# The last chunk's fourth convolution on TensorE in place of GpSimd, and the gates of two tiles in succession

## The chip, the cores and the metric

The kernel runs on one core of a Trainium2 chip. The metric is the device time of one execution in microseconds (us); of several runs the median is taken. The engines are TensorE (PE: products, and PEld: its weight loads), VectorE (DVE), ScalarE (ACT), GpSimd (POOL) and SyncE (SP), which issues the DMAs.

## The reference

Three layers follow one another on 4 batches of 576 tokens, all in float32:

```
attn_out = _attn_ref(q, k, v)                  # 8 heads of 64, rotary positions, softmax
x = attn_out as rows of 512                    # B*S = 2304 tokens
xn = (x - mu) / sqrt(var + 1e-6) * g_ln
x = x + relu(xn @ w_ch1) @ w_ch2               # 512 -> 2048 -> 512
for k in range(5):
    gate_pre += conv_w[k] * xp[:, k:k + S, :]  # causal convolution over tokens, one weight per feature
gate = 1 / (1 + exp(-gate_pre))
out = (gate * (x @ w_val)) @ w_out
```

## The kernel before

The attention runs over 16 pairs of heads. After it the 2304 tokens are worked on in five chunks, four of 512 tokens and a last one of 256 (`LAST`). Features lie on the partitions (four tiles of 128, index k), tokens along the free dimension. A product at full precision is made of three fp32r products, hi x hi, hi x lo and lo x hi (`products`, L898 to L900), so each operand is split into a rounded part (`x_hi`, made by a ScalarE cast) and the rest (`x_lo`, made by VectorE).

For chunks 0 to 3 the convolution, the gate and the last two layers of one chunk run under the up and down products of the next. The last chunk has nothing behind it, and has an ending of its own. The order of its steps is the list `ENDING`: every engine walks the same list and does what it has a handler for. Its steps, with the lines of before:

- `tail part`: x_hi from the down sums in PSUM (`ps_y`) by ScalarE, L1114, and x_lo by VectorE, L1311, for the four tiles.
- `tail keep`: ScalarE copies the sums to `x_t` in SBUF (L1119, tile names show it as spare), where the convolution reads them with four halo columns ahead. The copies go in the order `KEPT` = 3, 0, 1, 2, and the copy of tile k waits for split k.
- `tail value`: TensorE, 4 x 12 fp32r products into four banks (`tail_bank`: ps_ring0, ps_ring1, ps_h0, ps_h1).
- `tail conv`: for tiles 0, 1 and 2 by VectorE, one product by a scalar (L1325) and four multiply-adds (L1328); for tile 3 (`BY_POOL`) by GpSimd, nine instructions (L725, L728, L730), with `x_tok` as scratch.
- `tail sigmoid`: ScalarE, L1126. `tail gated`: VectorE multiplies the value sums by the gate, L1334. `tail gated part`: x_hi of the result by ScalarE, L1132, x_lo by VectorE, L1339.
- `tail project`: TensorE, for the tiles in the order 0, 1, 3, 2, each 12 fp32r products into `ps_y` as soon as its x_lo is there. Then four copies out of PSUM (L1137 by ScalarE, L1345 by VectorE) and four stores.

Each engine works its own instructions strictly in this order, so VectorE comes to gate 0 only behind convolutions 0 and 1.

Of the kernel before, what the change touches and what calls it, by code (L numbers as in the profile page):

```python
# [9 lines left out]
ALU = mybir.AluOpType  # L10
ACT = mybir.ActivationFunctionType
AX = mybir.AxisListType

P = 128
# [72 lines left out]
KT = DM // P  # L87
FT = FF // P
CONV = 5
# [88 lines left out]


ORDER = (0, 1, 3, 2)  # L180
KEPT = (3, 0, 1, 2)
BY_POOL = 3
ENDING = [("tail part", k) for k in range(KT)] + [("tail keep", k) for k in KEPT] + [("tail value", k) for k in range(KT)]
ENDING += [("tail conv", BY_POOL), ("tail conv", 0), ("tail sigmoid", 0), ("tail conv", 1), ("tail sigmoid", 1)]
for k in (0, 1):
    ENDING += [("tail gated", k), ("tail gated part", k)]
ENDING += [("tail conv", 2), ("tail sigmoid", BY_POOL), ("tail sigmoid", 2), ("tail gated", BY_POOL), ("tail gated part", BY_POOL),
         ("tail gated", 2), ("tail gated part", 2)]
ENDING += [("tail project", n) for n in range(KT)] + [("tail out", d) for d in range(KT)]
LAST_CHUNK = [step for step in CHUNK if step[0] != "keep"] + ENDING  # L190

# [10 lines left out]
def program(nc, qk, v, cos, sin, ident, g_ln, w_ch1, w_ch2, w_val, conv_w, w_out, out):  # L202
# [3 lines left out]
    with ExitStack() as ctx:  # L206
        def sem(name):
            return ctx.enter_context(nc.semaphore(name))
# [6 lines left out]
        x_tok = sb("x_tok", [P, 2, DM])  # L215

        spare = sb("spare", [P, KT * CH + KT * (HALO + CH)])
        gate = spare[:, 0:KT * CH].rearrange("p (k n) -> p k n", k=KT)
        x_t = spare[:, KT * CH:].rearrange("p (k n) -> p k n", k=KT)
        id_swap = sb("ident", [P, 2 * P])  # L220
        id_sb, swap_sb = id_swap[:, 0:P], id_swap[:, P:]
        g_tile = sb("g_ln", [P, KT])
        conv_sb = sb("conv_w", [P, KT, CONV])
        stats = sb("stats", [P, 2, 6])
# [93 lines left out]
        conv_loaded = sem("conv_loaded")  # L318
# [66 lines left out]
        tail_kept = sem("tail_kept")  # L385
        tail_values = sem("tail_values")
        tail_conv = sem("tail_conv")
        tail_pool_conv = sem("tail_pool_conv")
        tail_sigmoid = sem("tail_sigmoid")
        tail_gated = sem("tail_gated")  # L390
        tail_gated_hi = sem("tail_gated_hi")
# [56 lines left out]
        LAST_TURN = tiles_before(CHUNKS)  # L448
        LAST = CHS[CHUNKS - 1]
        tail_bank = ps_ring + ps_h  # L450

        def token_tile(c, t):
            return x_tok[:, t % 2, :] if c else head_tok[t]
# [7 lines left out]
        def run(handlers):  # L461
            for c in range(CHUNKS):
                for kind, n in FIRST_CHUNK if c == 0 else LAST_CHUNK if c == CHUNKS - 1 else CHUNK:
                    if kind in ("next stats", "next scale", "next turn", "next evict"):
                        if c + 1 < CHUNKS and n < NTS[c + 1] and kind[5:] in handlers:
                            handlers[kind[5:]](c + 1, n)
                    elif kind == "residual":
                        if n < NTS[c] and kind in handlers:
                            handlers[kind](c, n)
                    elif kind.startswith("last "):  # L470
                        if c and kind[5:] in handlers:
                            handlers[kind[5:]](c - 1, n)
                    elif kind in handlers:
                        handlers[kind](c, n)
# [179 lines left out]
        def _(pool):  # L654
# [50 lines left out]
                inverse_deviation(0, t)  # L705
            def halo_last(c, k):

                if k == KEPT[0]:
                    pool.wait_ge(conv_step, conv_done(c))
                    pool.tensor_copy(x_t[:, :, 0:HALO], x_t[:, :, CH:]).then_inc(halo_ready, 1)  # L710

            def conv_last(c, k):
                if k != BY_POOL:
                    return
                pool.wait_ge(out_stored, 16 * KT * c)
                pool.wait_ge(tail_kept, KEPT.index(k) + 1)
                pool.wait_ge(halo_ready, c + 1)
                pool.wait_ge(x_turned, LAST_TURN)
                out_ = gate[:, k, 0:LAST]
                term = x_tok[:, 0, 0:LAST]  # L720
                for w in range(CONV):
                    weight = conv_sb[:, k, w:w + 1].broadcast_to([P, LAST])
                    x = x_t[:, k, w:w + LAST]
                    if w == 0:
                        pool.tensor_tensor(out_, x, weight, ALU.mult).then_inc(tail_pool_conv, 1)  # L725
                    else:
                        pool.wait_ge(tail_pool_conv, 2 * w - 1)
                        pool.tensor_tensor(term, x, weight, ALU.mult).then_inc(tail_pool_conv, 1)  # L728
                        pool.wait_ge(tail_pool_conv, 2 * w)
                        pool.tensor_tensor(out_, out_, term, ALU.add).then_inc(tail_pool_conv, 1)  # L730

            run({"stats": inverse_deviation, "keep": halo, "tail keep": halo_last, "tail conv": conv_last})

        @block.tensor
        def _(pe):
# [225 lines left out]
            def value_last(c, k):  # L961
# [9 lines left out]
                if k == KT - 1:  # L971
                    last_one.then_inc(tail_values, 1)

            def project_last(c, n):
                k = ORDER[n]
                if n == 0:
                    pe.wait_ge(tail_kept, KT)
                pe.wait_ge(tail_gated_lo, n + 1)
                for d in range(KT):
                    last_one = products(ps_y[d][:, 0:LAST], [w[:, k, :] for w in last_wo], d,  # L980
                                        x_hi[:, k, 0:LAST], x_lo[:, k, 0:LAST], n == 0, n == KT - 1)
                    if n == KT - 1:
                        last_one.then_inc(tail_projected, 1)

            run({"turn": turn_rows, "residual": residual, "up": up, "down": down, "value": value, "project": project,
                 "tail value": value_last, "tail project": project_last})

        @block.scalar
        def _(act):
# [129 lines left out]
                act.copy(x_t[:, k, HALO:HALO + LAST], ps_y[k][:, 0:LAST]).then_inc(tail_kept, 1)  # L1119

            def sigmoid_last(c, k):
                if k == BY_POOL:
                    act.wait_ge(tail_pool_conv, 2 * CONV - 1)
                else:
                    act.wait_ge(tail_conv, CONV * (k + 1))
                act.activation(gate[:, k, 0:LAST], gate[:, k, 0:LAST], ACT.Sigmoid).then_inc(tail_sigmoid, 1)  # L1126

            def part_gated_last(c, k):
# [16 lines left out]
        def _(dve):  # L1145
# [166 lines left out]
                                  ALU.subtract).then_inc(tail_lo, 1)  # L1312

            def conv_last(c, k):
                if k == BY_POOL:
                    return
                if k == 0:
                    dve.wait_ge(out_stored, 16 * KT * c)
                dve.wait_ge(tail_kept, KEPT.index(k) + 1)
                dve.wait_ge(halo_ready, c + 1)  # L1320
                out_ = gate[:, k, 0:LAST]
                for w in range(CONV):
                    x = x_t[:, k, w:w + LAST]
                    if w == 0:
                        dve.tensor_scalar(out_, x, conv_sb[:, k, 0:1], None, ALU.mult).then_inc(tail_conv, 1)  # L1325
                    else:
                        dve.wait_ge(tail_conv, CONV * k + w)
                        dve.scalar_tensor_tensor(out=out_, in0=x, scalar=conv_sb[:, k, w:w + 1],  # L1328
                                                 in1=out_, op0=ALU.mult, op1=ALU.add).then_inc(tail_conv, 1)
# [53 lines left out]
```

## Time and profile before

| | us |
|---|---|
| three runs | 798.75, 799.05, 799.05 (median 799.05) |
| the profiled execution | 797.57 |
| its span | 795.8 |
| TensorE busy in the span | 772.4 (97%), 5500 records |
| VectorE busy | 410.6 (52%) |
| ScalarE busy | 310.1 (39%) |
| GpSimd busy | 219.4 (28%) |
| mean granted TensorE clock | 0.991 of full |

The span runs from the first to the last instruction of the profiled execution; its time is 1.8 us longer. Busy times of TensorE contain the overlap of pipelined products, so that a row's duration (0.28 us for a product of 256 columns) is longer than the distance to the next one (0.12 us). A plain fp32 product appears as two records, an fp32r one as one.

### The profile page before, as it was taken

The page shows a single profiled execution, that of the slowest core. Times are in us where ns is not written, and L with a number is a line of the kernel's source. Part 1 is how long each engine was busy: PE and PEld are TensorE (multiplying, and loading weights), DVE is VectorE, ACT ScalarE, POOL GpSimd, SP SyncE. Part 2 cuts the span into 40 slices and gives each one's busy share as a digit, 9 for nine tenths or more (in the row PEclk, how much of TensorE's full clock was granted, in tenths as well). Part 3 has the DMA queues.
Part 4 walks back from the last instruction along what each step waited for, and adds up shares of the span by engine and source line. Part 5 has one row for each costly group of instructions (what it writes and reads, how often), then busy time and mean ns, then how long its engine had stood idle before and what let it go on. Part 6 is the DMA issues. An engine that isn't in the chain of part 4 may idle for free.

```text
span 795.8 us, 13746 instructions
## 1 busy us (share of the span) xinstructions
PE 772.4 (97%) x5500; PEld 603.0 (76%) x5500; DVE 410.6 (52%) x751; ACT 310.1 (39%) x676; POOL 219.4 (28%) x130
## 2 busy tenths in 40 slices
PE   8999989999999999999999999999999999999996
PEld 4566666666666688888888888888888888889995
DVE  4777788777778643443623035622046440147216
ACT  3777776777777533233202123112132111132221
POOL 4999878898961000000001000000000010000002
PEclk8999999999999999999999999999999999999998
DMA  8687765577671643264002440020610030400800
GB/s 221 141 222 188 205 174 153 147 186 194 167 202 48 164 159 105 91 226 106 1 1 106 154 110 2 1 100 32 200 39 1 0 107 27 158 1 1 337 34 27
DMA packets 70735, 90.33 MB, mean 114 GB/s; under 512 B 24080, under 2 KB 52624, under 8 KB 67856
## 3 DMA queue, kind: packets, MB, share of 16 engines
q1 hardware_dynamic: 70240, 88.86, 39.0%
q8 instruction: 44, 0.72, 0.4%
q10 hardware_dynamic: 432, 0.59, 0.2%
q14 instruction: 19, 0.16, 0.1%
HBM read 62.53 MB, written 13.63 MB: 96 GB/s over the span
## 4 chain that ended last, share of the span: by engine, by line
PE 90%; DVE 6%; ACT 2%; issue 1%; DMA 1%; POOL 0%; SPq 0%; ACTq 0%; DVEq 0%; POOLq 0%
PE ps_out L825 10%; PE ps_y L899 8%; PE ps_y L898 8%; PE ps_y L900 8%; PE ps_h L899 8%; PE ps_h L898 8%; PE ps_h L900 8%; PE ps_scores L767 6%; PE ps_ring L898 4%; PE ps_ring L899 4%; PE ps_ring L900 4%; PE ps_turn L794 3%; DVE neg_max L1173 2%; PE ps_scores L769 2%; DVE w_lo L1207 1%
## 5 line engine op out<-in xcount | busy, mean ns | idle before, releaser
L1257 DVE SCALAR_TENSOR_TENSOR h_lo<-ps_h,h_hi 128x512 fp32r<-128x512 f32 (+1 forms) x80 | 51.0, 638 | 292.1 <-ACT h_hi L1064 292.1
L1064 ACT ACTIVATE h_hi<-ps_h 128x512 fp32r<-128x512 f32 (+1 forms) x80 | 44.5, 556 | 304.6 <-PE ps_h L900 304.5
L1009 ACT ACTIVATE probs<-ps_scores,neg_max 128x576 f32<-128x576 f32 (+1 forms) x160 | 118.6, 742 | 62.6 <-DVE neg_max L1173 61.1
L1173 DVE TENSOR_REDUCE neg_max<-ps_scores 128x1 f32<-128x576 f32 (+1 forms) x160 | 119.7, 751 | 44.8 <-PE ps_scores L769 36.2
L898 PE MATMUL ps_h<-normed_hi,w_hi 128*128 128x512 f32 (+1 forms) x320 | 119.7, 374 | 0.0
L899 PE MATMUL ps_h<-normed_lo,w_hi 128*128 128x512 f32 (+1 forms) x320 | 119.2, 373 | 0.0
L900 PE MATMUL ps_h<-normed_hi,w_lo 128*128 128x512 f32 (+1 forms) x320 | 119.2, 373 | 0.0
L898 PE MATMUL ps_y<-h_hi,w_hi 128*128 128x512 f32 (+1 forms) x320 | 118.9, 371 | 0.0
L900 PE MATMUL ps_y<-h_hi,w_lo 128*128 128x512 f32 (+1 forms) x320 | 118.3, 370 | 0.0
L899 PE MATMUL ps_y<-h_lo,w_hi 128*128 128x512 f32 (+1 forms) x320 | 118.3, 370 | 0.0
L689 POOL TENSOR_TENSOR rstd<-moments,eps 128x1 f32<-128x1 f32 x18 | 4.3, 240 | 401.4 <-DVE moments L1221 400.2
L767 PE MATMUL ps_scores<-moved 64*128 64x288 f32 (+1 forms) x420 | 90.0, 320 | 3.9 <-ACT probs L1009 3.9
L769 PE MATMUL ps_scores<-parts 64*128 64x288 f32 (+1 forms) x420 | 90.0, 320 | 0.0
L767 PEld LDWEIGHTS ps_scores<-moved 64*128 64x128 f32 (+1 forms) x420 | 57.1, 175 | 34.0 <-ACT probs L1009 17.3
L825 PE MATMUL ps_out<-pt,v_main 128*64 128x288 f32 x512 | 79.5, 421 | 1.1 <-ACT o_t L1022 0.6
L900 PEld LDWEIGHTS ps_h<-normed_hi,w_lo 128*128 128x128 f32 x320 | 60.2, 188 | 11.6
L899 PEld LDWEIGHTS ps_h<-normed_lo,w_hi 128*128 128x128 f32 x320 | 60.3, 188 | 11.3
L898 PEld LDWEIGHTS ps_h<-normed_hi,w_hi 128*128 128x128 f32 x320 | 60.3, 188 | 11.1
L898 PEld LDWEIGHTS ps_y<-h_hi,w_hi 128*128 128x128 f32 x320 | 60.4, 189 | 10.5
L899 PEld LDWEIGHTS ps_y<-h_lo,w_hi 128*128 128x128 f32 x320 | 60.4, 189 | 10.5
L900 PEld LDWEIGHTS ps_y<-h_hi,w_lo 128*128 128x128 f32 x320 | 60.4, 189 | 10.3
L769 PEld LDWEIGHTS ps_scores<-parts 64*128 64x128 f32 (+1 forms) x420 | 57.1, 175 | 0.0
(147 smaller groups left out, 1356.2 us busy)
## 6 DMA issues: line engine op xcount, KB each, us to landing
moved<-parts SPq DMA_DIRECT2D x28, 432.0 KB, 5.7
raw<-in_qk SPq DMA_DIRECT2D x15, 576.0 KB, 6.9
swapped<-in_qk SPq DMA_DIRECT2D x60, 144.0 KB, 5.3
spare<-in_w_ch SPq DMA_DIRECT2D x15, 512.0 KB, 3.8
v_main<-in_v SPq DMA_DIRECT2D x32, 128.0 KB, 2.4
x_scratch<-tokens SPq DMA_DIRECT2D x16, 256.0 KB, 2.4
wx_hi<-wo_hi_scratch SPq DMA_DIRECT2D x4, 1024.0 KB, 4.7
wx_lo<-wo_lo_scratch SPq DMA_DIRECT2D x4, 1024.0 KB, 8.4
```

The source lines that it names most:

```text
L767: pe.matmul(ps_scores[h][0:rows, 0, 0:NC], moved[par][across, a, start:start + rows], moved[par][across, b, S:], start=opens, stop=closes)
L769: last_one = pe.matmul(ps_scores[h][0:rows, 1, 0:NC], parts[par][native, a, start:start + rows], parts[par][native, b, S + NC:], start=ope ...
L794: last_low = pe.transpose(ps_turn[LOW][:, (n - 1) * TAIL:n * TAIL], p[low, keys[n - 1]:keys[n - 1] + P], id_sb[low, low])
L825: last_one = pe.matmul(ps_out[h * D:(h + 1) * D, 0:NC], lhs, pt[:, block_, cols], start=(n == 0), stop=(n == FULL))
L898: pe.matmul(out_, w_hi, hi, start=opens, stop=False)
L899: pe.matmul(out_, w_hi, lo, start=False, stop=False)
L900: return pe.matmul(out_, w_lo, hi, start=False, stop=closes)
L1009: act.activation(p[0:rows, h, :].rearrange("p (c n) -> p c n", c=2), ps_scores[h][0:rows, :, 0:NC], ACT.Exp, bias=neg_max[0:rows, par, t, ...
L1064: act.activation(h_hi[:, f % 2, 0:CHS[c]], ps_h[f % 2][:, 0:CHS[c]], ACT.Relu).then_inc(h_hi_ready, 1)
L1173: dve.tensor_reduce(neg_max[0:rows, pair % 2, t, h:h + 1], ps_scores[h][0:rows, :, 0:NC], AX.XY, ALU.max, negate=True).then_inc(max_ready, 1)
L1207: dve.scalar_tensor_tensor(out=lo[:, half, :], in0=like(first_places[n], hi)[:, half, :], scalar=g_tile[:, k + half:k + half + 1], in1=hi[ ...
L1257: dve.scalar_tensor_tensor(out=h_lo[:, f % 2, 0:CHS[c]], in0=ps_h[f % 2][:, 0:CHS[c]], scalar=0.0, in1=h_hi[:, f % 2, 0:CHS[c]].bitcast(F3 ...
```

## The change

TensorE makes the convolution of tile 3. A convolution with one weight per feature is a product with a diagonal matrix per tap: GpSimd multiplies the identity by the tap's weights (five 128x128 tiles in `x_tok`, L718 of the changed kernel), as soon as the last chunk's rows are turned, and TensorE adds five plain fp32 products of the tap tiles with shifted columns of `x_t` in the unused half of the bank ps_h1 (L970). ScalarE takes sigmoid 3 from there. GpSimd does no convolution any more. The keep copies go in the order 0, 1, 2, 3. VectorE does the gates of tiles 0 and 1 in succession, then their low parts; likewise for tiles 3 and 2.

```diff
--- before.py
+++ after.py
@@ -178,14 +178,13 @@
 
 
 ORDER = (0, 1, 3, 2)
-KEPT = (3, 0, 1, 2)
-BY_POOL = 3
-ENDING = [("tail part", k) for k in range(KT)] + [("tail keep", k) for k in KEPT] + [("tail value", k) for k in range(KT)]
-ENDING += [("tail conv", BY_POOL), ("tail conv", 0), ("tail sigmoid", 0), ("tail conv", 1), ("tail sigmoid", 1)]
-for k in (0, 1):
-    ENDING += [("tail gated", k), ("tail gated part", k)]
-ENDING += [("tail conv", 2), ("tail sigmoid", BY_POOL), ("tail sigmoid", 2), ("tail gated", BY_POOL), ("tail gated part", BY_POOL),
-         ("tail gated", 2), ("tail gated part", 2)]
+BY_PE = 3
+ENDING = [("tail taps", 0)] + [("tail part", k) for k in range(KT)] + [("tail keep", k) for k in range(KT)]
+ENDING += [("tail value", k) for k in range(KT)] + [("tail conv", BY_PE), ("tail conv", 0), ("tail sigmoid", 0), ("tail conv", 1),
+                                                     ("tail sigmoid", 1), ("tail gated", 0), ("tail gated", 1),
+                                                     ("tail gated part", 0), ("tail gated part", 1), ("tail conv", 2),
+                                                     ("tail sigmoid", BY_PE), ("tail sigmoid", 2), ("tail gated", BY_PE),
+                                                     ("tail gated", 2), ("tail gated part", BY_PE), ("tail gated part", 2)]
 ENDING += [("tail project", n) for n in range(KT)] + [("tail out", d) for d in range(KT)]
 LAST_CHUNK = [step for step in CHUNK if step[0] != "keep"] + ENDING
 
@@ -385,7 +384,8 @@
         tail_kept = sem("tail_kept")
         tail_values = sem("tail_values")
         tail_conv = sem("tail_conv")
-        tail_pool_conv = sem("tail_pool_conv")
+        taps_ready = sem("taps_ready")
+        tail_pe_conv = sem("tail_pe_conv")
         tail_sigmoid = sem("tail_sigmoid")
         tail_gated = sem("tail_gated")
         tail_gated_hi = sem("tail_gated_hi")
@@ -448,6 +448,8 @@
         LAST_TURN = tiles_before(CHUNKS)
         LAST = CHS[CHUNKS - 1]
         tail_bank = ps_ring + ps_h
+        taps = x_tok[:, :, :].rearrange("p a n -> p (a n)")[:, 0:CONV * P].rearrange("p (w n) -> p w n", w=CONV)
+        pe_conv = tail_bank[BY_PE][:, LAST:2 * LAST]
 
         def token_tile(c, t):
             return x_tok[:, t % 2, :] if c else head_tok[t]
@@ -705,31 +707,18 @@
                 inverse_deviation(0, t)
             def halo_last(c, k):
 
-                if k == KEPT[0]:
+                if k == 0:
                     pool.wait_ge(conv_step, conv_done(c))
                     pool.tensor_copy(x_t[:, :, 0:HALO], x_t[:, :, CH:]).then_inc(halo_ready, 1)
 
-            def conv_last(c, k):
-                if k != BY_POOL:
-                    return
-                pool.wait_ge(out_stored, 16 * KT * c)
-                pool.wait_ge(tail_kept, KEPT.index(k) + 1)
-                pool.wait_ge(halo_ready, c + 1)
+            def diagonal_taps(c, _):
                 pool.wait_ge(x_turned, LAST_TURN)
-                out_ = gate[:, k, 0:LAST]
-                term = x_tok[:, 0, 0:LAST]
+                pool.wait_ge(conv_loaded, 16)
                 for w in range(CONV):
-                    weight = conv_sb[:, k, w:w + 1].broadcast_to([P, LAST])
-                    x = x_t[:, k, w:w + LAST]
-                    if w == 0:
-                        pool.tensor_tensor(out_, x, weight, ALU.mult).then_inc(tail_pool_conv, 1)
-                    else:
-                        pool.wait_ge(tail_pool_conv, 2 * w - 1)
-                        pool.tensor_tensor(term, x, weight, ALU.mult).then_inc(tail_pool_conv, 1)
-                        pool.wait_ge(tail_pool_conv, 2 * w)
-                        pool.tensor_tensor(out_, out_, term, ALU.add).then_inc(tail_pool_conv, 1)
-
-            run({"stats": inverse_deviation, "keep": halo, "tail keep": halo_last, "tail conv": conv_last})
+                    pool.tensor_tensor(taps[:, w, :], id_sb, conv_sb[:, BY_PE, w:w + 1].broadcast_to([P, P]),
+                                       ALU.mult).then_inc(taps_ready, 1)
+
+            run({"stats": inverse_deviation, "keep": halo, "tail keep": halo_last, "tail taps": diagonal_taps})
 
         @block.tensor
         def _(pe):
@@ -971,6 +960,16 @@
                 if k == KT - 1:
                     last_one.then_inc(tail_values, 1)
 
+            def conv_last(c, k):
+                if k != BY_PE:
+                    return
+                pe.wait_ge(taps_ready, CONV)
+                pe.wait_ge(tail_kept, k + 1)
+                pe.wait_ge(halo_ready, c + 1)
+                for w in range(CONV):
+                    last_one = pe.matmul(pe_conv, taps[:, w, :], x_t[:, k, w:w + LAST], start=(w == 0), stop=(w == CONV - 1))
+                last_one.then_inc(tail_pe_conv, 1)
+
             def project_last(c, n):
                 k = ORDER[n]
                 if n == 0:
@@ -983,7 +982,7 @@
                         last_one.then_inc(tail_projected, 1)
 
             run({"turn": turn_rows, "residual": residual, "up": up, "down": down, "value": value, "project": project,
-                 "tail value": value_last, "tail project": project_last})
+                 "tail value": value_last, "tail conv": conv_last, "tail project": project_last})
 
         @block.scalar
         def _(act):
@@ -1119,10 +1118,12 @@
                 act.copy(x_t[:, k, HALO:HALO + LAST], ps_y[k][:, 0:LAST]).then_inc(tail_kept, 1)
 
             def sigmoid_last(c, k):
-                if k == BY_POOL:
-                    act.wait_ge(tail_pool_conv, 2 * CONV - 1)
-                else:
-                    act.wait_ge(tail_conv, CONV * (k + 1))
+                if k == BY_PE:
+                    act.wait_ge(tail_pe_conv, 1)
+                    act.wait_ge(out_stored, 16 * KT * c)
+                    act.activation(gate[:, k, 0:LAST], pe_conv, ACT.Sigmoid).then_inc(tail_sigmoid, 1)
+                    return
+                act.wait_ge(tail_conv, CONV * (k + 1))
                 act.activation(gate[:, k, 0:LAST], gate[:, k, 0:LAST], ACT.Sigmoid).then_inc(tail_sigmoid, 1)
 
             def part_gated_last(c, k):
@@ -1312,11 +1313,11 @@
                                   ALU.subtract).then_inc(tail_lo, 1)
 
             def conv_last(c, k):
-                if k == BY_POOL:
+                if k == BY_PE:
                     return
                 if k == 0:
                     dve.wait_ge(out_stored, 16 * KT * c)
-                dve.wait_ge(tail_kept, KEPT.index(k) + 1)
+                dve.wait_ge(tail_kept, k + 1)
                 dve.wait_ge(halo_ready, c + 1)
                 out_ = gate[:, k, 0:LAST]
                 for w in range(CONV):
```

On VectorE, from the first convolution to the last low part, before (`spare` is the gate tile or x_t, ps_ring0, ps_ring1, ps_h1 and ps_h0 are the value sums of tiles 0, 1, 3 and 2):

```order
L1325 TENSOR_SCALAR spare<-spare,conv_w 128x256 [waits halo_ready,tail_kept]
L1328 SCALAR_TENSOR_TENSOR spare<-spare,conv_w 128x256 [waits tail_conv] x4
L1334 TENSOR_TENSOR spare<-ps_ring0,spare 128x256 [waits tail_sigmoid,tail_values]
L1339 TENSOR_TENSOR x_lo<-spare,x_hi 128x256 [waits tail_gated_hi]
L1334 TENSOR_TENSOR spare<-ps_ring1,spare 128x256 [waits tail_sigmoid,tail_values]
L1339 TENSOR_TENSOR x_lo<-spare,x_hi 128x256 [waits tail_gated_hi]
L1325 TENSOR_SCALAR spare<-spare,conv_w 128x256 [waits halo_ready,tail_kept]
L1328 SCALAR_TENSOR_TENSOR spare<-spare,conv_w 128x256 [waits tail_conv] x4
L1334 TENSOR_TENSOR spare<-ps_h1,spare 128x256 [waits tail_sigmoid,tail_values]
L1339 TENSOR_TENSOR x_lo<-spare,x_hi 128x256 [waits tail_gated_hi]
L1334 TENSOR_TENSOR spare<-ps_h0,spare 128x256 [waits tail_sigmoid,tail_values]
L1339 TENSOR_TENSOR x_lo<-spare,x_hi 128x256 [waits tail_gated_hi]
```

and of the change:

```order
L1326 TENSOR_SCALAR spare<-spare,conv_w 128x256 [waits halo_ready,tail_kept]
L1329 SCALAR_TENSOR_TENSOR spare<-spare,conv_w 128x256 [waits tail_conv] x4
L1335 TENSOR_TENSOR spare<-ps_ring0,spare 128x256 [waits tail_sigmoid,tail_values]
L1335 TENSOR_TENSOR spare<-ps_ring1,spare 128x256 [waits tail_sigmoid,tail_values]
L1340 TENSOR_TENSOR x_lo<-spare,x_hi 128x256 [waits tail_gated_hi] x2
L1326 TENSOR_SCALAR spare<-spare,conv_w 128x256 [waits halo_ready,tail_kept]
L1329 SCALAR_TENSOR_TENSOR spare<-spare,conv_w 128x256 [waits tail_conv] x4
L1335 TENSOR_TENSOR spare<-ps_h1,spare 128x256 [waits tail_sigmoid,tail_values]
L1335 TENSOR_TENSOR spare<-ps_h0,spare 128x256 [waits tail_sigmoid,tail_values]
L1340 TENSOR_TENSOR x_lo<-spare,x_hi 128x256 [waits tail_gated_hi] x2
```

The second gate moved ahead of the first low part, in both pairs; the convolutions stand where they stood.

On TensorE, at the seam between the value products and the projection, before:

```order
L898 MATMUL ps_h1<-x_hi,w2_hi 128x256
L899 MATMUL ps_h1<-x_lo,w2_hi 128x256
L900 MATMUL ps_h1<-x_hi,w2_lo 128x256
L898 MATMUL ps_y0<-x_hi,w2_hi 128x256 [waits tail_gated_lo,tail_kept]
L899 MATMUL ps_y0<-x_lo,w2_hi 128x256
```

and of the change (`x_tok` holds the taps, `spare` is x_t):

```order
L887 MATMUL ps_h1<-x_hi,w2_hi 128x256
L888 MATMUL ps_h1<-x_lo,w2_hi 128x256
L889 MATMUL ps_h1<-x_hi,w2_lo 128x256
L970 MATMUL ps_h1<-spare,x_tok 128x256 [waits halo_ready,tail_kept,taps_ready]
L970 MATMUL ps_h1<-spare,x_tok 128x256 x4
L887 MATMUL ps_y0<-x_hi,w2_hi 128x256 [waits tail_gated_lo,tail_kept]
L888 MATMUL ps_y0<-x_lo,w2_hi 128x256
```

Five products stand between the last value product and the first of the projection, with a wait for the taps, the keep copies and the halo.

## Rows read from the trace of the kernel before

**Rows 1.** The page, chain that ended last, by engine.
```profile
PE 90%; DVE 6%; ACT 2%; issue 1%; DMA 1%; POOL 0%; SPq 0%; ACTq 0%; DVEq 0%; POOLq 0%
```

**Rows 2.** Stretches: start:end, its us, busy us per engine (instructions), granted clock, DMA.
```profile
772.50:779.60 7.10, 7.09 (x58) 6.78 (x57) 5.65 (x10) 3.04 (x9) 4.13 (x6) 1.00 0.01 2
779.60:783.20 3.60, 0.00 (x0) 0.00 (x0) 3.46 (x6) 0.33 (x2) 2.23 (x4) 1.00 0.00 0
783.20:784.20 1.00, 0.00 (x0) 0.00 (x0) 0.53 (x2) 0.44 (x2) 0.00 (x0) 0.50 0.00 0
784.20:789.90 5.70, 5.66 (x26) 5.69 (x27) 4.14 (x11) 1.87 (x5) 0.00 (x0) 0.50 0.00 1
```

**Rows 3.** Timeline of TensorE: start, us, instruction, [idle before <- what ended it].
```profile
779.32 0.28 PE L900 MATMUL ps_h<-x_hi,w_lo 128*128 128x256 f32 x1
784.24 0.55 PE L898 MATMUL ps_y<-x_hi,w_hi 128*128 128x256 f32 x1 [4.64 <-DVE x_lo L1339]
...
790.08 0.28 PE L898 MATMUL ps_y<-x_hi,w_hi 128*128 128x256 f32 x1
...
792.47 0.28 PE L900 MATMUL ps_y<-x_hi,w_lo 128*128 128x256 f32 x1
```

**Rows 4.** Timeline of VectorE in the ending; a row's us are of all its xN.
```profile
773.03 1.50 DVE L1311 TENSOR_TENSOR x_lo<-ps_y,x_hi 128x256 fp32r<-128x256 f32 x4 [1.36 <-ACT x_hi L1114]
775.31 0.53 DVE L1325 TENSOR_SCALAR spare<-spare,conv_w 128x256 f32<-128x256 f32 x1 [0.77 <-ACT spare L1119]
775.88 3.30 DVE L1328 SCALAR_TENSOR_TENSOR spare<-spare,conv_w 128x256 f32<-128x256 f32 x4
779.10 0.70 DVE L1325 TENSOR_SCALAR spare<-spare,conv_w 128x256 f32<-128x256 f32 x1
...
782.78 0.42 DVE L1334 TENSOR_TENSOR spare<-ps_ring,spare 128x256 f32<-128x256 f32 x1
783.67 0.43 DVE L1339 TENSOR_TENSOR x_lo<-spare,x_hi 128x256 fp32r<-128x256 f32 x1 [0.47 <-ACT x_hi L1132]
...
785.24 0.35 DVE L1325 TENSOR_SCALAR spare<-spare,conv_w 128x256 f32<-128x256 f32 x1
785.63 2.05 DVE L1328 SCALAR_TENSOR_TENSOR spare<-spare,conv_w 128x256 f32<-128x256 f32 x4
787.59 0.42 DVE L1334 TENSOR_TENSOR spare<-ps_h,spare 128x256 f32<-128x256 f32 x1
```

**Rows 5.** Timeline of ScalarE in the ending.
```profile
772.63 1.45 ACT L1114 CAST x_hi<-ps_y 128x256 fp32r<-128x256 f32 x4 [1.42 <-PE ps_y L900]
774.57 1.20 ACT L1119 COPY spare<-ps_y 128x256 f32<-128x256 f32 x4 [0.49 <-DVE x_lo L1311]
...
782.90 0.42 ACT L1126 ACTIVATE spare<-spare 128x256 f32<-128x256 f32 x1 [3.27 <-DVE spare L1328]
783.23 0.41 ACT L1132 CAST x_hi<-spare 128x256 fp32r<-128x256 f32 x1
```

**Rows 6.** Timeline of GpSimd in the ending: first and last of nine.
```profile
775.08 0.61 POOL L725 TENSOR_TENSOR spare<-spare,conv_w 128x256 f32<-128x256 f32 x1 [44.96 <-ACT spare L1119]
...
781.28 0.78 POOL L730 TENSOR_TENSOR spare<-spare,x_tok 128x256 f32<-128x256 f32 x1
```

**Rows 7.** L857: duration ns min/median/max, first and last start.
```profile
L857 PE MATMUL ps_ring<-ident,x_tok x44: 270/272/273, 338.5 to 681.2; 128*128 128x128 f32 x44
```

**Rows 8.** Early timelines of TensorE's products and weight loads (PEld).
```profile
8.05 2.74 PE L864 MATMUL ps_out<-zeros 128*128 128x512 f32 x6
...
8.48 0.19 PEld L864 LDWEIGHTS ps_out<-zeros 128*128 128x128 f32 x1 [0.24 <-issue]
```

**Rows 9.** Early timeline of TensorE: two idles in front of products.
```profile
13.82 0.99 PE L760 MATMUL ps_scores<-tokens 64*128 64x288 f32 x3 [1.85 <-ACT probs L1009]
...
23.64 0.45 PE L752 MATMUL ps_scores<-spare 64*64 64x288 f32 x1 [0.55 <-ACT probs L1009]
```

**Rows 10.** An early stretch, columns as in rows 2.
```profile
15.00:20.00 5.00, 4.73 (x39) 2.98 (x36) 3.24 (x6) 2.98 (x7) 4.92 (x2) 0.52 0.94 227
```

## The prediction

> **What bounds the kernel now.** I read the chain of waits first: TensorE holds 90% of it and VectorE 6% [rows 1]. Then the table of stretches over the last 23 us, since the change touches only the ending. TensorE is full until 779.60 us (the value products); it makes nothing for 4.6 us; then it makes the 48 products of the last projection, most at half clock [rows 2]. The timelines of each engine say why. The first projection product starts at 784.24 after 4.64 us of idling for x_lo of L1339, which VectorE writes [rows 3]. So the gap is VectorE's: four splits from 773.03, convolution 0 from 775.31, convolution 1 from 779.10, the first gate at 782.78, its low part at 783.67 [rows 4]. The value sums were there at 779.60 and sigmoid 0 long before; the gate waited only for VectorE to get to it.
>
> Two things make VectorE late. It starts convolution 0 at 775.31, when ScalarE's second keep copy is done: the first copy is tile 3, for GpSimd, and it waits for the fourth split, so that copies begin at 774.57 only [rows 5]. And convolutions 0 and 1 take 3.79 and 3.68 us from start to start, while convolution 2 takes 2.35 (785.24 to 787.59): its four accumulating steps take 2.05 us where those of convolution 0 take 3.30 [rows 4]. The difference beside them is GpSimd, whose nine steps lie between 775.08 and 782.06 [rows 6]. During convolution 2 GpSimd does nothing (0 instructions in the fourth stretch of [rows 2]).
>
> **VectorE, without GpSimd beside it.** Keep copy 0 now waits for the first split alone, and ScalarE is free at about 774.1 (its casts run 772.63 to 774.08, [rows 5]), so it ends near 774.5. VectorE's own four splits end at 774.53 [rows 4], so convolution 0 starts at about 774.5: 0.8 earlier. With 2.35 for each convolution, convolution 1 starts at 776.9 and ends at 779.2 to 779.3. Sigmoid 1 (0.42, from 782.90 now [rows 5]) is over at 779.8. Gate 0 needs the value sums: their last product starts at 779.32 and lasts 0.28 [rows 3], so gate 0 starts at 779.64, which is 3.14 before 782.78. Here the bound changes hands: VectorE now idles some 0.4 us for TensorE.
>
> From gate 0 to the first projection product takes 1.46 us now (782.78, ScalarE's cast 783.23, low part 783.67, product 784.24 [rows 3 to 5]). Gate 1 goes in between, but starts 0.34 after gate 0 (as the low part and the next instruction stand 0.34 apart) and ends before the cast does, so it delays nothing. Tile 0 is ready for TensorE at 781.10. Low part 0 is at 780.53, low part 1 at 780.88, convolution 2 starts at 781.22 and ends at 783.6.
>
> The second pair: sigmoid 2 at 783.70 to 784.12, gate 3 on VectorE at 783.57, gate 2 at 784.16, low part 3 at 784.50 (the cast of tile 3 runs 784.03 to 784.44), low part 2 at 785.07. With 0.57 from the low part's start to the product (783.67 to 784.24), TensorE may start tile 3 at 785.07 and tile 2 at 785.64.
>
> **TensorE, with five plain fp32 products more.** They wait for taps, keep copies and the halo. GpSimd writes the taps once the last chunk's rows are turned, and the last turn starts at 681.2 [rows 7]; GpSimd is idle there, and has 45 us of idling yet before 775.08 [rows 6]. Five multiplications of 128x128 cost at most five of its 128x256 ones, 0.61 each [rows 6], some 3 us against 90 us of room: nothing on the path. So the products start directly behind the values, at 779.44. Their price: six records (three plain fp32 products of 512 columns, 128x128 weights) take 2.74 us, the last lasting 0.59, so 0.43 per record, two records a product: 0.86 for 512 columns, 0.43 for 256, at full clock [rows 8]. Five take 2.15, and TensorE is free at 781.59. Bounds: 0.12 each if they ran like the fp32r products [rows 3], so 0.6 in all; and at most 4.05 if each of ten records also waited for its weight load of 0.19 [rows 8]. I take 0.43, since that row has the same kind, type and weights, and its six loads lay inside it.
>
> The Trainium skill (TensorE: Matmul & The Clock Gate, Part 3, The mechanism) has a rule that speaks against this: a weight load overlaps a product in flight only when they use different row groups. By that rule, ten loads of about 107 ns (an estimate by the same page's P / 1.2) would add 1.1 us to the five products; the projection would start at 782.7, tile 3 would find TensorE busy until 785.5, and the whole would take 794.9 us. The trace doesn't agree for the products here: loads and products of the same rows stand inside one another in [rows 8].
>
> Sigmoid 3 then runs from PSUM at 781.8 to 782.2, before it is wanted (gate 3 at 783.57): no cost.
>
> **The sum.** Tiles 0 and 1 of the projection start at 781.59, not at 781.10: TensorE has the later end there. At full clock a product takes 0.12 (20 from 790.08 to 792.47 [rows 3]), so 24 take 2.87: done at 784.46. TensorE then waits 0.6 for tile 3 (785.07), and makes the last 24: the last product starts at 785.07 + 23 x 0.12 = 787.82. Now it starts at 792.47 [rows 3]. The gain is **4.65 us**; the copies and stores behind it are as before. It is made of 2.65 by which the projection starts earlier, and 2.5 of clock (now 28 products take 5.84 us, 784.24 to 790.08, where 0.12 each would make 3.35), less the new wait of 0.6; 0.1 is rounding. For the clock, TensorE's gaps afterwards, none at 781 and 0.6 at 784.5, stand against 4.64 now. I take full clock, since a gap of 0.55 us early on left the clock up, and the present gap left it at 1.00 for its first 3.6 us [rows 2, 9].
>
> The profiled execution took 797.57 us (span 795.8), so the sum against it is 797.57 - 4.65 = 792.92. It lies 1.5 below the median of the three runs, 799.05; since the result is a median, I predict 799.05 - 4.65 = **794.4 us**.
>
> **Rivals.**
> *A: GpSimd isn't what slows convolutions 0 and 1.* Then they keep some 3.75 each: gate 0 at 782.0, first projection product at 783.47, convolution 2 from 783.6, tile 3 at 787.45, last product at 790.2: gain 2.3, 796.8 us. Against it: two speeds of one instruction, which part exactly with GpSimd's work [rows 4, 6]. 5%.
> *B: the weight loads of the plain products stand in line.* Ten records of 0.21 + 0.19 end at 783.47; then 48 products without a gap, the last at 789.1: gain 3.4, 795.7 us. The loads inside [rows 8] speak against it; the rule named above would make this case. 6%.
> *C: the clock falls before or at the projection all the same.* Early in the kernel it fell to half behind an idle of 1.85 us and work with holes (0.52 in 15 to 20 us [rows 9, 10]). With 48 products at 0.21 from 781.59 the last starts at 791.5: gain 1.0, 798.1 us, within what counts as no change. For it: the plain products are an unusual load; against it: they ran at full clock in [rows 8], and TensorE has no real gap. 7%.
> *D, on the other side: TensorE runs the plain products at half clock too, in front of the projection.* The place is L970, ahead of L887 in TensorE's order. Five take 4.3, the projection starts at 783.74, cold: its last product starts at 783.74 + 47 x 0.21 = 793.6, 1.1 later than now: 800.2 us. It decides once the cold projection starts after 782.6, that is, when a plain product takes over 0.63. If the loads stood in line as well (1.9 more), 802.1. TensorE's full clock up to 779.6 speaks against it. 3%.
> *E: the move doesn't matter, TensorE takes the taps late.* If GpSimd's taps were still pending at 779.4, it would hold the projection. The 90 us of room exclude it, under 1%.
>
> **The numbers.** My forecast has 79%, A 5, B 6, C 7, D 3. About 0.2%, 1.6 us, can be told from no change here. Faster by more: forecast, A, B, about 0.90; within: C and half of D, 0.08; slower: 0.02. Range: the lower end is the forecast with TensorE's 0.6 wait at 784.5 gone and the runs' spread, 793.2; the upper end takes in B and A, 796.8. C and D are left out.
>
> **What would show it.** Right: convolutions 0 and 1 with steps of about 0.5, no GpSimd instruction after 730; gate 0 some 0.04 behind the last value product; ten records at L970 in 2.15 us; the first projection product about 0.1 us behind them, 0.12 apart, with a short wait for the third tile; granted clock 1.00 throughout. Wrong: steps of 0.8 (A); L970 records 0.4 apart (B); products 0.21 apart in the projection (C, D).

## The result and the profile after

The changed kernel takes 794.62 us in the median of 6 runs, against 799.05 before, so the medians differ by 4.4 us. The ratio estimated from the runs of both is 0.9936, with a 95% interval of 0.9909 to 0.9962: 5.1 us less on 799.05, between 3.0 and 7.3. The prediction was 794.4.

One thing must be set right before the two profiles are compared. The profiled execution of the changed kernel has a span of 794.8 us, only 1.0 less than that of before:

```profile
core 0: 794.8 us, clock 0.996
```

Its attention stage happened to last longer. The first up product of chunk 0 starts at 273.8 in it, and at 270.0 in the profile of before; from there to the last one it is 500.1 and 500.3 us. The rows, before and after, give the first and the last start:

```profile
L898 PE MATMUL ps_h<-normed_hi,w_hi x320: 281/393/482, 270.0 to 770.3; 128*128 128x512 f32 x128, 128*128 128x256 f32 x32
L887 PE MATMUL ps_h<-normed_hi,w_hi x320: 281/393/482, 273.8 to 773.9; 128*128 128x512 f32 x128, 128*128 128x256 f32 x32
```

In the ten profiles of this study that first start lies between 270.0 and 276.6 us, in no order by kernel, and the distance from first to last is 500.0 to 500.3 in each. So the profiles differ in the attention stage, of which the change touches no instruction. For everything that follows I use a measure that leaves it out, **the ending**: from the start of the last value product to the start of the last projection product. It was 792.47 - 779.32 = 13.15 us before [rows 3]. It is 791.45 - 782.91 = **8.54** after, 4.61 less. Each ending comes from one profiled execution; how well it repeats can be seen from gate 0, which starts 0.31 to 0.32 us behind the last value product in the changed kernel and in four of its five variants (all but the one with GpSimd busy).

TensorE in the ending, after:

```profile
782.91 0.28 PE L889 MATMUL ps_h<-x_hi,w_lo 128*128 128x256 f32 x1
783.03 2.32 PE L970 MATMUL ps_h<-spare,x_tok 128*128 128x256 f32 x10
785.00 0.47 PE L887 MATMUL ps_y<-x_hi,w_hi 128*128 128x256 f32 x1
785.30 0.28 PE L888 MATMUL ps_y<-x_lo,w_hi 128*128 128x256 f32 x1
...
788.59 0.39 PE L887 MATMUL ps_y<-x_hi,w_hi 128*128 128x256 f32 x1 [0.39 <-DVE x_lo L1340]
...
791.45 0.28 PE L889 MATMUL ps_y<-x_hi,w_lo 128*128 128x256 f32 x1
```

and the stretches (the first is still the value products and what precedes them; start:end, length, busy us per engine with instructions in the order PE, PEld, DVE, ACT, POOL, granted clock, DMA), which answer to [rows 2]:

```profile
775.70:782.90 7.20, 7.20 (x61) 7.09 (x60) 5.91 (x14) 3.02 (x10) 0.00 (x0) 1.00 0.01 2
783.00:785.20 2.20, 2.20 (x13) 1.93 (x12) 1.80 (x6) 1.01 (x3) 0.00 (x0) 1.00 0.00 0
785.20:788.20 3.00, 3.00 (x25) 2.80 (x23) 2.67 (x7) 1.13 (x3) 0.00 (x0) 1.00 0.00 0
788.20:788.60 0.40, 0.01 (x2) 0.01 (x1) 0.34 (x2) 0.36 (x1) 0.00 (x0) 1.00 0.00 0
788.60:791.80 3.20, 3.13 (x24) 2.93 (x24) 0.88 (x3) 0.79 (x3) 0.00 (x0) 1.00 0.01 3
```

The gap of 4.64 us in front of the projection is gone: ten records of L970 stand in its place, and the projection starts 2.09 behind the last value product, not 4.92. The clock stays at 1.00, and the products 0.12 apart. There is one new wait of 0.39, for tile 3, at 788.59; counted in starts of products it is 0.54 (788.59 - 787.93, less the usual 0.12).

VectorE, which answers to [rows 4]:

```profile
776.63 1.50 DVE L1312 TENSOR_TENSOR x_lo<-ps_y,x_hi 128x256 fp32r<-128x256 f32 x4 [1.37 <-ACT x_hi L1113]
778.04 0.35 DVE L1326 TENSOR_SCALAR spare<-spare,conv_w 128x256 f32<-128x256 f32 x1
778.43 2.05 DVE L1329 SCALAR_TENSOR_TENSOR spare<-spare,conv_w 128x256 f32<-128x256 f32 x4
780.39 0.35 DVE L1326 TENSOR_SCALAR spare<-spare,conv_w 128x256 f32<-128x256 f32 x1
780.77 2.05 DVE L1329 SCALAR_TENSOR_TENSOR spare<-spare,conv_w 128x256 f32<-128x256 f32 x4
783.23 0.76 DVE L1335 TENSOR_TENSOR spare<-ps_ring,spare 128x256 f32<-128x256 f32 x2 [0.40 <-PE ps_h L889]
784.12 0.76 DVE L1340 TENSOR_TENSOR x_lo<-spare,x_hi 128x256 fp32r<-128x256 f32 x2
784.80 0.35 DVE L1326 TENSOR_SCALAR spare<-spare,conv_w 128x256 f32<-128x256 f32 x1
785.18 2.05 DVE L1329 SCALAR_TENSOR_TENSOR spare<-spare,conv_w 128x256 f32<-128x256 f32 x4
787.15 0.42 DVE L1335 TENSOR_TENSOR spare<-ps_h,spare 128x256 f32<-128x256 f32 x1
787.78 0.42 DVE L1335 TENSOR_TENSOR spare<-ps_h,spare 128x256 f32<-128x256 f32 x1 [0.22 <-ACT spare L1127]
788.13 0.98 DVE L1340 TENSOR_TENSOR x_lo<-spare,x_hi 128x256 fp32r<-128x256 f32 x2
```

The steps of convolutions 0 and 1 take 2.05 us for four, as those of convolution 2 always did. Gate 0 follows at 783.23, behind an idle of 0.40 that ends with the last value product: VectorE waits for TensorE there. Two rows of ScalarE: the keep copies now start at 777.57 with no wait in front of them, and sigmoid 3 comes from PSUM when the five products are done:

```profile
777.57 1.21 ACT L1118 COPY spare<-ps_y 128x256 f32<-128x256 f32 x4
...
785.38 0.39 ACT L1124 ACTIVATE spare<-ps_h 128x256 f32<-128x256 f32 x1 [0.96 <-PE ps_h L970]
```

GpSimd writes the taps in 1.84 us at 685.4, and its last work is the halo:

```profile
685.39 1.84 POOL L718 TENSOR_TENSOR x_tok<-ident,conv_w 128x128 f32<-128x128 f32 x5 [29.20 <-PE ps_ring L846]
733.71 0.20 POOL L712 COPY spare<-spare 128x16 f32<-128x16 f32 x1 [46.48 <-DVE spare L1283]
```

### The profile page after: what moved, and what is told of

Its sections match the earlier page's. It is cut to its first block, busy times and chain, and to the rows that moved or that the text cites. A ratio compares the mean times of both kernels' runs of the same rounds, so it can differ in the third digit from the quotient of the medians.

```text
span 794.8 us, 13763 instructions
## 1 busy us (share of the span) xinstructions
PE 774.7 (97%) x5510; PEld 603.1 (76%) x5510; DVE 407.5 (51%) x751; ACT 310.3 (39%) x676; POOL 215.3 (27%) x126
## 4 chain that ended last, share of the span: by engine, by line
PE 87%; DVE 5%; DMA 3%; POOL 2%; ACT 1%; issue 1%; SPq 1%; ACTq 0%; DVEq 0%; POOLq 0%
PE ps_out L814 9%; PE ps_h L888 8%; PE ps_h L887 8%; PE ps_h L889 8%; PE ps_y L888 8%; PE ps_y L889 8%; PE ps_y L887 8%; PE ps_scores L756 7%; PE ps_ring L887 4%; PE ps_ring L888 4%; PE ps_ring L889 4%; PE ps_turn L783 3%; DVE neg_max L1174 2%; PE ps_scores L758 2%; DVE w_lo L1208 1%; DMA wx_lo<-wo_lo_scratch 1%
```

## The experiments

Eight kernels ran, each timed in five rounds. Their ratios to the kernel before have intervals of about 0.005, some 4 us, which tell the large effects from nothing but not one variant from the next. The endings, one profiled execution each, are what the argument below rests on:

| kernel | ratio to before (95% interval) | ending, us |
|---|---|---|
| before | 1 | 13.15 |
| before, gap of TensorE filled | 0.9998 (0.9976 to 1.0021) | 12.50 |
| before, keep order alone | 0.9982 (0.9956 to 1.0008) | 12.26 |
| changed, GpSimd busy beside | 0.9986 (0.9961 to 1.0011) | 11.38 |
| changed, ten products | 0.9955 (0.9929 to 0.9981) | 10.06 |
| before, no convolution on GpSimd | 0.9938 (0.9910 to 0.9966) | 9.74 |
| changed, gates in turn | 0.9955 (0.9930 to 0.9981) | 9.36 |
| **changed** | 0.9936 (0.9909 to 0.9962) | 8.54 |
| changed, no products | 0.9947 (0.9923 to 0.9971) | 8.54 |
| changed, one step ahead | 0.9961 (0.9935 to 0.9986) | 8.16 |

### Is it GpSimd that slows VectorE?

Taken away, in the kernel before:

```diff
-            run({"stats": inverse_deviation, "keep": halo, "tail keep": halo_last, "tail conv": conv_last})
+            run({"stats": inverse_deviation, "keep": halo, "tail keep": halo_last})
...
-                    act.wait_ge(tail_pool_conv, 2 * CONV - 1)
...
+                    act.wait_ge(tail_kept, KT)
+                    act.wait_ge(out_stored, 16 * KT * c)
+                    act.activation(gate[:, k, 0:LAST], x_t[:, k, HALO:HALO + LAST], ACT.Sigmoid).then_inc(tail_sigmoid, 1)
```

> The kernel before with GpSimd's nine convolution instructions left out (so gate 3 is the sigmoid of the unconvolved x, and that part of the computation is missing); nothing else moves. I measure the ending from the start of the last value product to the start of the last projection product: 13.15 us before, 8.54 after the change. Theory (GpSimd is what slows VectorE): the four steps of convolutions 0 and 1 take 2.05 us instead of 3.30, gate 0 comes 2.8 us earlier, and the ending is about 9.7 us if the clock stays full, 3.4 us less than before. Rival A (GpSimd is not the cause): steps stay at 3.3 us, ending 13.15.

VectorE's first convolution in that run:

```profile
777.03 0.35 DVE L1327 TENSOR_SCALAR spare<-spare,conv_w 128x256 f32<-128x256 f32 x1 [0.77 <-ACT spare L1119]
777.42 2.05 DVE L1330 SCALAR_TENSOR_TENSOR spare<-spare,conv_w 128x256 f32<-128x256 f32 x4
```

The start relative to the last value product is that of before (4.01 us ahead of it in both), the copies' order is that of before, and still the first step takes 0.35 instead of 0.53, and the four others 2.05 instead of 3.30. The ending is 9.74, 3.41 less: the theory's 9.7.

Put back, in the changed kernel, as nine instructions that serve nothing:

```diff
+            def idle_work(c, k):
+                if k != BY_PE:
+                    return
+                pool.wait_ge(tail_kept, 1)
...
+                term = x_tok[:, 1, LAST:2 * LAST]
+                for w in range(2 * CONV - 1):
...
+                    pool.tensor_tensor(term, x_t[:, 0, 0:LAST], conv_sb[:, 0, 0:1].broadcast_to([P, LAST]) if w % 2 == 0 else term,
+                                       ALU.mult).then_inc(pool_beside, 1)
```

> The changed kernel with nine multiplications of 128x256 added on GpSimd behind the first keep copy, into a scratch that nobody reads. Theory: they slow the steps of convolutions 0 and 1 to about 0.8 us each (3.3 for four), gate 0 starts about 2.4 us later, TensorE idles about 1.9 us in front of the projection, ending 10.8 us with the clock full. Rival (the speed of the steps has another cause, for instance the order of the keep copies): steps stay at 0.5 us, ending 8.54.

```profile
780.86 0.75 DVE L1340 TENSOR_SCALAR spare<-spare,conv_w 128x256 f32<-128x256 f32 x1
781.64 3.31 DVE L1343 SCALAR_TENSOR_TENSOR spare<-spare,conv_w 128x256 f32<-128x256 f32 x4
784.87 0.82 DVE L1340 TENSOR_SCALAR spare<-spare,conv_w 128x256 f32<-128x256 f32 x1
785.73 2.93 DVE L1343 SCALAR_TENSOR_TENSOR spare<-spare,conv_w 128x256 f32<-128x256 f32 x4
```

Both convolutions are slow again, with 3.31 and 2.93 us for four steps, and more than half of the gain is gone (ending 11.38; the ratio of 0.9986 can't be told from 1). The direction and the steps are the theory's, the ending is 0.6 longer than I wrote: gate 0 came 2.5 us later (2.4 expected), but gate 1 then waited 0.22 more for sigmoid 1, all of VectorE's chain behind it moved by 2.8, and TensorE waited 1.03 us for tile 3, where it waits 0.39 in the changed kernel:

```profile
790.11 0.35 PE L901 MATMUL ps_y<-x_hi,w_hi 128*128 128x256 f32 x1 [1.95 <-DVE x_lo L1354]
...
794.24 0.39 PE L901 MATMUL ps_y<-x_hi,w_hi 128*128 128x256 f32 x1 [1.03 <-DVE x_lo L1354]
```

I had not followed the chain to tile 3.

Together the two runs show it from both sides: the same VectorE instructions cost 0.5 us alone and 0.8 beside GpSimd. The Trainium skill (SBUF — State Buffer, Who interferes with whom) says that a VectorE instruction with two SBUF inputs contends with a GpSimd instruction that reads SBUF, and that copies and scalar multiplications can too. The trace agrees with both: the multiply-adds go from 0.51 us to about 0.8 each, the first steps from 0.35 to between 0.53 and 0.82. The same section of the Trainium skill speaks of an exclusive lock on the shared ports, in which the loser is blocked for the other's whole instruction. Here the ten steps of the kernel before lost 0.28 us each on average (3.79 + 3.68 - 2 x 2.35, by ten), less than half of the 0.61 to 0.80 that a GpSimd instruction took. Both runs change all of GpSimd's work at once, so they don't show which of its accesses it is that slows VectorE.

### The order of the gates

The changed kernel, with each gate followed by its own low part again:

```diff
-                                                     ("tail sigmoid", 1), ("tail gated", 0), ("tail gated", 1),
-                                                     ("tail gated part", 0), ("tail gated part", 1), ("tail conv", 2),
+                                                     ("tail sigmoid", 1), ("tail gated", 0), ("tail gated part", 0),
+                                                     ("tail gated", 1), ("tail gated part", 1), ("tail conv", 2),
```

(and the second pair likewise)

> The changed kernel with the gates and low parts in turn again, as before (gate 0, low part 0, gate 1, low part 1; likewise 3 and 2). Theory: convolution 2 starts 0.9 us later, TensorE waits about 1.3 us instead of 0.5 for tile 3, ending 9.4 us instead of 8.54. Rival (the gates' order is worth nothing, all comes from GpSimd's silence and the clock): ending 8.54.

```profile
787.42 0.39 PE L887 MATMUL ps_y<-x_hi,w_hi 128*128 128x256 f32 x1 [1.21 <-DVE x_lo L1340]
```

The wait for tile 3 is 1.21 instead of 0.39 us, and the ending 9.36: the gates in succession are worth 0.82. VectorE's rows of this run show that the first pair alone brings it:

```profile
783.71 0.35 DVE L1326 TENSOR_SCALAR spare<-spare,conv_w 128x256 f32<-128x256 f32 x1
...
786.06 0.42 DVE L1335 TENSOR_TENSOR spare<-ps_h,spare 128x256 f32<-128x256 f32 x1
786.95 0.42 DVE L1340 TENSOR_TENSOR x_lo<-spare,x_hi 128x256 fp32r<-128x256 f32 x1 [0.47 <-ACT x_hi L1133]
```

Convolution 2 starts 2.79 behind the last value product (at 780.92) here and 1.89 in the changed kernel, 0.90 earlier. But low part 3, for which TensorE waits, follows gate 3 by 0.89 here and by 0.98 in the changed kernel, where gate 2 stands between them. So the second swap costs 0.09. With the first pair swapped alone the ending would be about 8.45, an estimate from these rows; no run shows it.

### What the five products cost

Twice as many:

```diff
-                for w in range(CONV):
-                    last_one = pe.matmul(pe_conv, taps[:, w, :], x_t[:, k, w:w + LAST], start=(w == 0), stop=(w == CONV - 1))
+                for _ in range(2):
+                    for w in range(CONV):
+                        last_one = pe.matmul(pe_conv, taps[:, w, :], x_t[:, k, w:w + LAST], start=(w == 0), stop=(w == CONV - 1))
```

> The changed kernel with the five plain products made twice (the second time starting the sum anew, so the result is the same). Theory: another 2.15 us, or a little less; TensorE's wait for tile 3 (0.5) is used up first, so the ending grows by 1.5 to 1.6, to 10.1 us. Rival (weight loads in line): twenty records 0.4 apart, 8 us, ending 14. Rival (the products hide under other waits altogether): 8.54.

```profile
782.61 4.48 PE L971 MATMUL ps_h<-spare,x_tok 128*128 128x256 f32 x20
```

Twenty records take 4.48 us where ten took 2.32: 0.216 a record, 0.43 a product. The ending grows by 1.52 to 10.06: the first 0.6 us of the 2.16 are taken by the wait for tile 3 (0.54, counted in starts). And none at all (in the changed kernel, sigmoid 3 from the unconvolved x):

```diff
-                 "tail value": value_last, "tail conv": conv_last, "tail project": project_last})
+                 "tail value": value_last, "tail project": project_last})
```

> The changed kernel without the five products (gate 3 is the sigmoid of the unconvolved x; that part of the computation is missing). TensorE idles about 1.7 us instead. Theory: the end is set by VectorE's tile 3, so the ending stays at 8.5 us, as long as the clock stays full. Rival (TensorE's products cost their 2 us on the path): ending 6.5 to 7. Rival (even a gap of 1.7 us costs the clock): longer than 8.5, up to 13.

```profile
783.78 0.36 PE L887 MATMUL ps_y<-x_hi,w_hi 128*128 128x256 f32 x1 [1.51 <-DVE x_lo L1340]
...
787.68 0.39 PE L887 MATMUL ps_y<-x_hi,w_hi 128*128 128x256 f32 x1 [0.80 <-DVE x_lo L1340]
```

TensorE now waits 1.51 and 0.80, and the ending is 8.54, the same as with the products. They are free, since tile 3 comes from VectorE at the same time in either case.

### What the clock is worth

In the kernel before, products that nobody reads fill TensorE's gap:

```diff
+            def fill(c, k):
+                if k != BY_POOL:
+                    return
+                pe.wait_ge(tail_kept, KT)
+                pe.wait_ge(halo_ready, c + 1)
+                for _ in range(9):
+                    pe.matmul(ps_y[KT - 1][:, LAST:2 * LAST], id_sb, x_t[:, 0, 0:LAST], start=True, stop=True)
```

> The kernel before with nine plain fp32 products of the identity on TensorE between the values and the projection, into an unused half of a bank (nobody reads them); they take about 3.9 us of the 4.6 us gap. VectorE, ScalarE and GpSimd do what they did. Theory (2.5 us of the gain are the clock, and plain fp32 products keep it up): the projection starts at the same distance from the values, but runs at full clock, 0.12 us a product; ending 10.6 us instead of 13.15. Rival (the clock falls all the same, or the gain is VectorE's alone): ending 13.15.

```profile
782.69 4.05 PE L980 MATMUL ps_y<-spare,ident 128*128 128x256 f32 x18
787.50 0.36 PE L898 MATMUL ps_y<-x_hi,w_hi 128*128 128x256 f32 x1 [0.77 <-DVE x_lo L1347]
...
792.22 0.39 PE L898 MATMUL ps_y<-x_hi,w_hi 128*128 128x256 f32 x1 [1.61 <-DVE x_lo L1347]
```

The stretch from the projection's start in that run, columns as above:

```profile
787.50:792.20 4.70, 3.11 (x24) 2.91 (x24) 3.62 (x10) 1.46 (x4) 0.00 (x0) 1.00 0.00 0
```

The clock stayed full, as the theory had it; yet the ending is 12.50 (795.07 - 782.57), not 10.6. **This expectation was wrong**, and with it a sentence of the prediction. TensorE finishes tiles 0 and 1 sooner, and then waits 1.61 us for tile 3, whose low part VectorE writes when it always did (9.17 us behind the last value product, in both kernels). Of the 2.5 us that the expectation counted for faster products 0.65 reach the end.

### The keep order alone

```diff
-KEPT = (3, 0, 1, 2)
+KEPT = (0, 1, 2, 3)
```

> The kernel before with the keep copies in the order 0, 1, 2, 3 and nothing else. Theory: convolution 0 starts 0.8 us earlier, of which GpSimd's slowing takes nothing or little back (it starts 0.8 later now and ends later); gate 0 0.8 to 1.2 us earlier, ending 11.9 to 12.4 us instead of 13.15. Rival (the order of the copies is worth nothing): 13.15. Rival (GpSimd's later end now holds sigmoid 3 and slows convolution 2): above 13.15.

```profile
788.40:794.00 5.60, 5.60 (x26) 5.60 (x27) 4.05 (x11) 1.86 (x5) 0.00 (x0) 0.50 0.01 1
```

The ending is 12.26, 0.89 less, though the projection still runs at half clock. Convolution 0 starts 0.85 earlier and gate 0 1.07 earlier, within what was expected. The fear that GpSimd's later end would hold sigmoid 3 and slow convolution 2 did not come true: it was over 3.06 us behind the last value product, sigmoid 3 started at 4.38, and convolution 2 took its 2.05 us.

### A version that goes further

The first step of convolution 2 goes ahead of gate 0:

```diff
-                                                     ("tail sigmoid", 1), ("tail gated", 0), ("tail gated", 1),
+                                                     ("tail sigmoid", 1), ("tail begin", 2), ("tail gated", 0), ("tail gated", 1),
...
-                for w in range(CONV):
+                for w in range(1 if k == 2 else 0, CONV):
...
+            def begin_last(c, k):
+                dve.wait_ge(tail_kept, k + 1)
+                dve.tensor_scalar(gate[:, k, 0:LAST], x_t[:, k, 0:LAST], conv_sb[:, k, 0:1], None, ALU.mult).then_inc(tail_conv, 1)
```

> A version that could beat the changed kernel: the first step of convolution 2 is put ahead of gate 0, into VectorE's 0.4 us wait for the value sums. Theory: everything on VectorE behind the low part of tile 1 comes 0.35 us earlier, TensorE's wait for tile 3 falls from 0.5 to 0.15, ending 8.2 us instead of 8.54; too little for the time alone to show. Rival: gate 0 is held up by the step instead, ending 8.54 or more.

```profile
781.73 0.35 DVE L1334 TENSOR_SCALAR spare<-spare,conv_w 128x256 f32<-128x256 f32 x1
782.22 0.76 DVE L1339 TENSOR_TENSOR spare<-ps_ring,spare 128x256 f32<-128x256 f32 x2
```

The first step of convolution 2 fits into VectorE's wait, gate 0 is where it was (0.32 behind the last value product), and the ending is 8.16, 0.38 less. By the ending this is the shortest of all; by time (0.9961, 0.9935 to 0.9986) it can't be told from the changed kernel.

## Why the prediction was right, and which step was not

**VectorE.** Within 0.04 us at each of the following points. In us behind the last value product, forecast and measured: gate 0 0.32 and 0.32; convolution 2 1.90 and 1.89; gate 3 4.25 and 4.24; gate 2 4.84 and 4.87; low part 3 5.18 and 5.22. Keep order and GpSimd's silence both do what was said, and the bound moved to the value sums, as the 0.40 of idling shows.

**The five products.** 0.43 each was right: from 783.03 to the second projection product, less one product, is 2.15. Rival B, which the rule on weight loads would make (the Trainium skill, TensorE: Matmul & The Clock Gate, Part 3, The mechanism), isn't what happens here. The ten loads lie within the ten products:

```profile
782.91 2.03 PEld L970 LDWEIGHTS ps_h<-spare,x_tok 128*128 128x128 f32 x10
```

2.03 us of loads beside 2.32 of products, and no time added; twenty records cost twice as much, not more. The run without them shows that they cost nothing on the path. The prediction had put 0.5 us of them on the start of the projection and covered it by the wait for tile 3; that holds too.

**The sum.** 4.65 forecast, 4.61 measured in the ending. Its end, tile 3 ready plus 24 products, was the right way to reckon. The ending is the sharper test: that the median, 794.62, came within 0.3 us of the 794.4 forecast is partly luck, as the interval of the gain is 4 us wide. TensorE took tile 3 up 5.68 behind the last value product; forecast 5.75.

**Its parts: the step that failed.** The prediction wrote that the 4.65 are "made of 2.65 by which the projection starts earlier, and 2.5 of clock (...), less the new wait of 0.6". As arithmetic that describes the two timelines, but for a miscount: from 784.24 to 790.08 there are 27 steps from product to product, not 28, so that the term is 2.6, and nothing is left over for rounding. As a price of the clock it failed. In the filled gap the clock alone was full, and 0.65 us came of it. The term isn't a fixed price either: in the changed kernel, whose tiles are ready early, a clock down for all 48 products would cost far more (2.09 + 47 x 0.21 = 12.0 in place of 8.54, an estimate that no run shows). What the clock is worth depends on when VectorE's tiles are ready, and the prediction gave it as a term of its own. In seven of the ten kernels (all but before, before with the keep order alone, and ten products) the end is set by when low part 3 is written. The runs build up the gain in another way, each step against the one ahead; in another order the steps would have other sizes:

| step | ending | gain |
|---|---|---|
| before | 13.15 | |
| GpSimd silent | 9.74 | 3.41 |
| and keep order, and the products on TensorE | 9.36 | 0.38 |
| and gates in succession | 8.54 | 0.82 |

The 3.41 hold 2.76 by which gate 0 came earlier (3.46 to 0.70 behind the last value product) and the 0.65 that the half clock had cost. The keep order gives 0.89 by itself in the kernel before but only 0.38 here, where gate 0 meets the value sums: gate 0 comes 0.38 earlier (0.70 to 0.32). The products give nothing of their own, as the run without them shows; what they do is take the work off GpSimd.

**The rivals.** A fell by both runs on GpSimd, B by the loads above. C and D did not come: the clock was full throughout the ending of the changed kernel. C's price would hold only with the clock down for all 48 products; in the run with GpSimd silent it fell for a part of them (last section) and nothing was lost, as TensorE had to wait for tile 3 anyway. E fell by the taps, written 96 us ahead.

## What to carry to other kernels

Work given to GpSimd because it is idle isn't free when VectorE is the engine on the path: nine steps there cost the two convolutions beside them 2.8 us on top of 4.7. An engine with a gap, here TensorE, can take such work even in a dear form, as long as its next step waits for someone else: compare the gap with the work, and look whose wait comes last. And before a slow clock is counted as a loss, ask what the engine would wait for if it were fast: here three quarters of that loss (all but 0.65 of 2.6 us) would have been a wait for VectorE.

## What the runs showed of the hardware

Plain fp32 products cost 0.43 us for 256 columns at full clock, as two records each, against 0.12 for an fp32r product, with the weight loads (0.19 a record) inside. They kept the clock up: behind the filled gap of the kernel before the projection ran at 1.00, behind the empty one at 0.50 for its first 5.7 us.

Idles of nearly the same length did not have the same effect on the clock. Behind 1.95 us (GpSimd busy beside) and 1.51 us (no products) it stayed at 1.00. Behind 1.88 us in the run with GpSimd silent the first seven products of the projection came 0.12 us apart and the next sixteen steps were 0.21; the clock had fallen, as the two stretches show:

```profile
781.30:783.20 1.90, 0.02 (x2) 0.04 (x1) 1.40 (x4) 0.74 (x2) 0.00 (x0) 1.00 0.00 0
783.20:786.40 3.20, 3.20 (x18) 3.20 (x19) 2.58 (x7) 0.72 (x2) 0.00 (x0) 0.62 0.00 0
```

That run still ended when tile 3 let it. So in these runs a gap of about 2 us in front of the projection was a risk rather than a fixed price. Why the attention stage takes 270.0 us in one execution and 276.6 in another was not tried, and stays open.
